# Attention on Trainium2: where the next loads stand in the DMA queue, and in which order VectorE takes its three operations of a step

**Profiler page.** One profiled execution on the slowest core, in us unless ns is written; L12 is line 12 of the kernel. 1 busy time (PEld: TensorE's weight loads), 2 busy tenths in 40 slices (PEclk: granted clock), 3 DMA queues, 4 the chain that ended last, 5 costly groups with the idle time before them and its releaser, 6 DMA issues. The chain is left out here.

```text
span 1145.5 us, 19294 instructions
## 1 busy us (share of the span) xinstructions
PE 1080.2 (94%) x6170; PEld 901.9 (79%) x6170; DVE 613.5 (54%) x1355; ACT 441.2 (39%) x917; POOL 447.9 (39%) x496
## 2 busy tenths in 40 slices
PE   3899999999999999999999999999589999999996
PEld 3778887888788888888888888887378888888885
DVE  4789999999544444444444444443652329570510
ACT  4677787687422111111111111112324344344332
POOL 4588887786300000000000000000336778886761
PEclk9999999999999999999999999999699999999999
DMA  8888999986310000000000000003552436572100
GB/s 183 218 226 242 242 247 277 244 229 168 96 56 19 20 19 19 19 26 22 21 24 19 19 19 19 9 9 130 171 198 81 152 112 199 186 229 65 56 27 1
DMA packets 66059, 123.55 MB, mean 108 GB/s; under 512 B 9326, under 2 KB 20606, under 8 KB 65986
## 3 DMA queue, kind: packets, MB, share of 16 engines
q1 hardware_dynamic: 61362, 109.96, 33.1%
q0 software_dynamic: 4032, 11.50, 3.3%
q10 hardware_dynamic: 592, 1.16, 0.4%
HBM read 70.52 MB, written 16.14 MB: 76 GB/s over the span
## 5 line engine op out<-in xcount | busy, mean ns | idle before, releaser
L893 POOL TENSOR_SCALAR mean<-ssum 128x1 f32<-128x1 f32 x17 | 3.2, 191 | 432.4 <-ACT sq L1030 432.4
L1112 DVE TENSOR_TENSOR gs<-scores,sig 128x512 f32<-128x512 f32 x54 | 37.3, 691 | 200.9 <-ACT sig L1036 200.9
L441 PE MATMUL heads_out<-v_hl,pTH 128*128 128x208 f32 (+1 forms) x480 | 111.5, 280 | 18.1 <-DVE pTL L637 15.5
L1036 ACT ACTIVATE sig<-scores 128x512 f32<-128x512 f32 x54 | 32.3, 598 | 243.1 <-PE scores L68 243.1
L1611 DVE CAST wH<-w_raw 128x1024 fp32r<-128x1024 f32 x56 | 49.2, 880 | 128.4 <-PE ph L1464 84.9
L441 PEld LDWEIGHTS heads_out<-v_hl,pTH 128*128 128x128 f32 (+1 forms) x480 | 81.6, 173 | 29.2 <-DVE pTL L637 27.9
L442 PE MATMUL heads_out<-v_hl,pTL 128*128 128x208 f32 (+1 forms) x480 | 101.4, 258 | 0.0
L1621 DVE TENSOR_TENSOR wL<-w_raw,wH 128x1024 fp32r<-128x1024 f32 x62 | 90.3, 1463 | 0.0
L637 DVE TENSOR_TENSOR pTL<-turned,pTH 128x128 fp32r<-128x128 f32 (+4 forms) x160 | 76.4, 478 | 25.5 <-ACT pTH L523 25.2
L65 PE MATMUL scores<-gvH,xH 128*128 128x512 f32 x216 | 88.9, 412 | 0.3 <-PEq L87 0.3
L959 PE MATMUL py<-woH,sH 128*128 128x512 f32 x216 | 87.1, 403 | 1.6 <-DVE sL L1123 1.6
(11 more groups left out here) (224 smaller groups left out, 2890.9 us busy)
## 6 DMA issues: line engine op xcount, KB each, us to landing
w_raw<-w SPq DMA_DIRECT2D x64, 512.0 KB, 4.3
kH_st<-kH SPq DMA_DIRECT2D x64, 144.0 KB, 2.8
kL_st<-kL SPq DMA_DIRECT2D x62, 144.0 KB, 2.9
gv_raw<-gv_chunks SPq DMA_DIRECT2D x12, 512.0 KB, 5.4
v_raw<-v_pairs SPq DMA_DIRECT2D x16, 320.0 KB, 3.6
q_st<-qH SPq DMA_DIRECT2D x32, 144.0 KB, 2.9
q_st<-qL SPq DMA_DIRECT2D x32, 144.0 KB, 2.9
phi_st<-phiH SPq DMA_DIRECT2D x32, 144.0 KB, 3.6
```

What stands on the lines that cost most here:

```text
L441: pe.matmul(to, pTH[g % 2][:, part], values, start=False, stop=False, skip_group_check=True)
```

**Old kernel.**

| | us |
|---|---|
| Median of three runs (lowest, highest) | 1145.64 (1142.37, 1158.02) |
| Profiled execution, its own time | 1147.2 |
| Span of the profile | 1145.5 |
| PE busy over the span | 1080.2 (94%) |
| DVE busy | 613.5 (54%) |
| ACT busy | 441.2 (39%) |
| POOL busy | 447.9 (39%) |
| DMA, mean | 108 GB/s |

**Task.**

```python
B, H, S, D = 4, 8, 576, 64
scores = scale * np.matmul(q, k.transpose(0, 1, 3, 2))
scores = np.where(causal, -1000000000.0, scores)
scores = scores - scores.max(-1, keepdims=True)
a = np.exp(scores)
a /= a.sum(-1, keepdims=True) + 1e-09
local = np.matmul(a, v)
q_p = phi(q)                      # where(x > 0, x, exp(x) - 1) + 1
mem_out = (q_p @ M_prev) / (q_p @ z_prev + 1e-06)
out = g * mem_out + (1 - g) * local      # g = sigmoid(beta), by head
...
```

**Modification.** In SyncE's program `stack_qk` does the stacks of one head instead of two. Between the two calls stand the loads of the pair after next, k first and then q; before, both stacks came first, and q was loaded ahead of k. In VectorE's program, `low_probs(g - 3)` is moved ahead of `row_max(g)`.

```diff
-            def stack_qk(n):
+            def stack_qk(n, a):
                 sp.wait_ge(qk_split, n + 1)
                 if n >= 2:
                     sp.wait_ge(sc_done, 2 * NT * (n - 1))
-                for a in range(2):
-                    head = slice(a * D, (a + 1) * D)
-                    for dst, first, second in ((q_st, qH, qL), (kH_st, kH, kH), (kL_st, kL, kL)):
-                        to = dst[n % 2][a]
...
+                head = slice(a * D, (a + 1) * D)
+                for dst, first, second in ((q_st, qH, qL), (kH_st, kH, kH), (kL_st, kL, kL)):
+                    to = dst[n % 2][a]
...
                 elif n + 1 < PAIRS:
-                    stack_qk(n + 1)
+                    stack_qk(n + 1, 0)
                 if 2 <= n + 2 < PAIRS:
+                    load_k(n + 2)
                     load_q(n + 2)
-                    load_k(n + 2)
+                if 1 <= n + 1 < PAIRS:
+                    stack_qk(n + 1, 1)
...
                 if 0 <= g - 5 < STEPS:
                     gather_out(g - 5)
+                if 0 <= g - 3 < STEPS:
+                    low_probs(g - 3)
                 if g < STEPS:
                     row_max(g)
-                if 0 <= g - 3 < STEPS:
-                    low_probs(g - 3)
```

More of the change, by code:

```diff
@@ L223, in stack_qk @@
                     sp.wait_ge(sc_done, 2 * NT * (n - 1))
-                for a in range(2):
-                    head = slice(a * D, (a + 1) * D)
-                    for dst, first, second in ((q_st, qH, qL), (kH_st, kH, kH), (kL_st, kL, kL)):
-                        to = dst[n % 2][a]
[L228 to L231, removed]
+                head = slice(a * D, (a + 1) * D)
+                for dst, first, second in ((q_st, qH, qL), (kH_st, kH, kH), (kL_st, kL, kL)):
+                    to = dst[n % 2][a]
+                    sp.dma_start(to[0:D, 0:S].bitcast(F32), first[head, :].bitcast(F32)
+                                 ).then_inc(qk_stacked[a], 16)
+                    sp.dma_start(to[D:P, 0:S].bitcast(F32), second[head, :].bitcast(F32)
+                                 ).then_inc(qk_stacked[a], 16)
             def stack_phi(n):
```

**After the run.** The changed kernel took 1199.87 us (median of 4 runs, 1198.03 to 1201.04), against 1145.77 us for the kernel before on the same chip. The difference of the medians is 54.1 us. The range of the prediction was 1176 to 1226 us.

A forecast was written before the change was run, and what follows sets the result against it. It took attention to be bound by a VectorE-ScalarE chain closing once a step: 18.7 us a pair, 20.0 with extras, against 16.7, so 3.3 x 16 = 53 us more. It predicted 1198 us, range 1176 to 1226.

The forecast's parts named there:

- this chain: In attention, maximum, exponent, copy and rest on VectorE and ScalarE must close once a step, before once in two: 18.7 us a pair.
- the sum of the chain's links: Attention price per head from means of maxima, rests, exponents and copies: 10.0 us, 9.4 after overlaps and handoffs.
- the four groups: Per head in attention: maxima 2.65 us, rests 2.39, exponents 2.83, copies 2.16.
- the overlap of neighbours: Neighbouring operations on one engine overlap by about 0.1 us; a handoff adds 0.03 us.
- what sticks out: Denominators and coefficients with a gather, about 0.25 us each time; k scale plus q cast about 0.3: 20.0 us a pair.
- The growth forecast: Attention pairs go from 16.7 to 20.0 us, 3.3 us more, times 16 pairs: 53 us more.
- the level before: Attention before the change: 12 heads' work in 100 us, so 8.3 us a head and 16.7 us a pair.
- What binds the kernel before: In attention, VectorE is the fullest engine beside TensorE and idles little but for waits for ScalarE's copy.
- The loads between the stacks: Earlier loads remove ScalarE's 1.5 us k wait a pair; alone at most 16 x 1.5 = 24 us gained.
- the q cast's wait for the later stacks: The q cast waits for both heads' stacks, now ending the queue, returning some of the k-wait gain; no size given.

**Why the prediction was right, and where its steps were off.**

**The main cause.** The kernel became slower because the new order on VectorE joined maximum, exponent, high copy and low rest into one chain that has to be run through once in every step. The prediction named this chain, and that step was right. The rest of tile g-3 needs ScalarE's copy of g-3; ScalarE makes it behind the exponent of g-1; that exponent needs the maximum of g-1; and VectorE now takes the maximum of g only after that rest. (The high copy is ScalarE's rounded copy of the transposed probabilities, the low rest what it leaves, made by VectorE.) Before, the maximum of g stood behind the rest of g-4 only, whose copy stands behind the exponent of g-2, so the same loop spanned two steps. With this order alone, and the queue as before, the kernel took 1200.09 us, as much as with the whole change (1199.87 us), against 1147.05 us for the kernel before beside it. With the whole change kept and only ScalarE's copy put ahead of its exponent, which opens the chain from the other engine, it took 1151.51 us, and VectorE's wait for the copy fell from 44.3 to 2.5 us (60 to 300 us). The PSUM page of the Trainium skill (PSUM — Partial Sum Buffer, Engine vs sequencer instructions) says that the queues of ScalarE and VectorE are strictly first in, first out; the trace agrees, since the maximum of 143.11 us waited behind a rest that waited 0.46 us for its copy.

**The size, by the sum of the chain's links: right, the last digit by luck.** The prediction added the means of the four groups to 10.0 us a head; less the overlap of neighbours this gave 18.7 us a pair, and 20.0 with what sticks out. Measured over eleven pairs: 20.46 us after, 17.20 before. The growth forecast was 3.3 us a pair, the one measured 3.26. That these agree so closely is luck: the level before was read 0.5 us low, from a count of whole heads in 100 us (16.7 us), and the level after came out 0.5 us low for another reason, the terms below, and the two errors cancelled in the difference. The chain itself can be followed through the timelines of the changed kernel. In all 110 steps from 79.3 to 304.4 us the exponent starts 0.03 or 0.04 us after its maximum ends, and the maximum starts 0.07 to 0.09 us before the rest ahead of it ends. Durations, overlaps and handoffs add up to 19.0 us a pair, near the 18.7 of the prediction.

**The terms for what sticks out: mis-sized.** The coefficients were taken at 0.72 us, their mean before. After, they took 1.23 us (100 to 200 us), and the denominators 0.65 us instead of 0.79. Where the coefficients took 1.27 us, the next rest started at 145.10 us though its copy had ended at 144.45: 0.65 us late, where the sum had 0.25. Over the 110 steps these small operations hold up the rests by 1.5 us a pair, where the sum had 4 x 0.25 = 1.0; the scale of k and the cast of q, put at 0.3 us, hold up no exponent. Within rounding, 19.0 and 1.5 make the 20.46 measured.

**What binds the kernel before: off.** The prediction called VectorE the fullest engine beside TensorE, idle little but for ScalarE's copy. That fullness alone was not the limit. With denominators, inverses and coefficients left out for 30 of 32 heads, VectorE was busy 77.04 instead of 92.75 us of 100 to 200 us, and the kernel took 1148.89 us, against 1146.47 us for the kernel before beside it: no gain. ScalarE's wait for the load of k stayed, 28.7 us of it. Neither relieving VectorE nor moving the loads helped by itself; both together took 1139.24 us (ratio 0.9926). That is what two limits close together would give, VectorE's time and the round through the load of k.

**The loads between the stacks, at most 24 us to gain, some of it returned by the q cast's wait for the later stacks: wrong in what became of it.** ScalarE's wait for the load of k did vanish, 24.6 us of it. Yet with the loads alone moved the kernel took 1153.64 us, 0.4% slower than before (interval 0.1 to 0.7%) and 18.07 instead of 17.20 us a pair, and the q cast waited no longer than before. (Nor do those stacks end the queue, as the prediction has it: the stacks of phi and the load of v still come after them.) The time went into VectorE: the operations that read two SBUF operands (denominators, coefficients, sum for phi) took 19.2 us more from 70 to 270 us, and VectorE was busy 97.74 instead of 92.75 us of 100 to 200 us. With denominators, inverses and coefficients left out in both, moving the loads took the kernel from 1148.89 to 1139.24 us, and there the q cast did wait, 13.8 us instead of 3.4. Under the new order on VectorE the moved loads were worth nothing (1200.09 us without them, 1199.87 with): with the order alone changed, ScalarE no longer waits for k, since the longer step gives the load time to land.

**What stays open.** Putting the rest and the gather each one step later kept the new order and gave 1181.8 us, with TensorE's weight load waiting 32.4 us for the gather. A later rest with the gather where it was wasn't tried, nor ScalarE's new order together with VectorE's old one. Leaving out denominators, inverses and coefficients takes away both their plain time and their stretching, so the share of each is not shown. Nor is it shown why, with the loads moved, VectorE's small operations fall so much more often beside a long GpSimd operation; it may be no more than a shift of phase, and no run tests that.

**What to carry to other kernels.**

When two operations of an in-order engine change places, write down for each which instruction of the other engine it waits for, and follow the loop round until it comes back; then count how many steps the loop spans. Here a loop that closed in one step cost the sum of its links, 20.46 us a pair, while VectorE was busy only 82 of 100 us, and it could be opened on either engine, by the order on VectorE or by the order on ScalarE. A wait that is taken away from one engine is a gain only if the next engine has room: here the removal of 24.6 us of waiting for a DMA gave nothing until VectorE was relieved.

**What the runs showed of the hardware.**

The same VectorE operation of 128x10 elements can take very different times. In the kernel before, the denominators took 0.15 to 1.48 us (shortest, median, longest in ns, then the first and last start):

```profile
L653 DVE TENSOR_TENSOR den<-o_sb,eps x32: 150/492/1476, 33.5 to 296.6; 128x10 f32<-128x10 f32 x32
```

With the copy ahead of the exponent the longest took 2.19 us. It goes by what GpSimd is doing: from 20 to 300 us of the kernel before, 39 of 64 denominators and coefficients took over 0.45 us, and each of these ended 0.01 to 0.04 us after an operation of GpSimd ended. The same holds for 48 of 61 with the loads alone moved and for 39 of 52 in the changed kernel. With the loads alone moved, the timeline of GpSimd reads

```profile
142.47 1.43 POOL L313 TENSOR_TENSOR kL<-k_raw,kH 128x576 fp32r<-128x576 f32 x1
```

and that of VectorE

```profile
141.51 0.20 DVE L659 RECIPROCAL rden<-den 128x10 f32<-128x10 f32 x1
...
142.78 1.15 DVE L665 TENSOR_TENSOR coef<-rden,gates 128x10 f32<-128x10 f32 x1
143.85 0.41 DVE L647 TENSOR_REDUCE o_sb<-heads_out 128x130 f32<-128x260 f32 x1
```

The coefficients end at 143.93 us, 0.03 us behind GpSimd's subtraction (143.90). In the kernel before, the same operation started at 143.33 us, ended at 143.73 and took 0.40 us, behind a subtraction that ended at 143.69. In the changed kernel it ran from 143.58 to 144.85, beside one that ended at 144.81. The inverse, which reads one tensor, stayed at 0.19 to 0.22 us in every kernel, and the gather out of PSUM at a mean of 0.40 to 0.41. The Trainium skill (SBUF — State Buffer, Who interferes with whom) says: "A DVE instruction with two SBUF inputs contends with a GpSimd instruction that reads SBUF". The traces agree, and give the price in this kernel: with the loads alone moved, and the same operations on both engines, 19.2 us more of VectorE's time over 200 us.
